# Attention heads on alternating partitions, and the first expert's weights loaded in place

**Profile.** The page is one execution under the profiler, slowest core; times in us unless marked ns, Lnnn a source line. Parts: engine busy times, 40 slices in busy tenths (PEclk is TensorE's granted clock), DMA queues, the critical chain, the costliest instruction groups (busy, mean ns, idle before and its releaser), DMA issues.

```text
span 1086.6 us, 16499 instructions
## 1 busy us (share of the span) xinstructions
PE 1000.0 (92%) x5904; PEld 817.4 (75%) x5905; DVE 471.7 (43%) x846; ACT 257.1 (24%) x405; POOL 174.0 (16%) x120
## 2 busy tenths in 40 slices
PE   4788783899999999998899999999999999999995
PEld 3677662688888888886678888888888888888884
DVE  6455554532222232222565454454554545445442
ACT  2233231112222112222122222222222222222220
POOL 2021022650008191000730010010000001001001
PEclk9888967899999999999899999999999999999999
DMA  9999954541113342120300010110100001001001
GB/s 215 230 264 295 278 205 150 182 165 48 39 39 116 126 139 103 39 77 19 126 1 16 24 39 1 40 39 1 40 10 29 5 33 39 0 0 39 1 1 39
DMA packets 29773, 88.26 MB, mean 81 GB/s; under 512 B 4512, under 2 KB 4512, under 8 KB 29728
## 3 DMA queue, kind: packets, MB, share of 16 engines
q1 hardware_dynamic: 15888, 47.18, 16.1%
q0 software_dynamic: 8736, 31.49, 8.4%
q10 hardware_dynamic: 5104, 8.98, 2.3%
HBM read 66.08 MB, written 21.54 MB: 81 GB/s over the span
## 4 chain that ended last, share of the span: by engine, by line
PE 81%; DMA 9%; DVE 3%; issue 2%; SPq 2%; ACT 1%; POOL 1%; ACTq 0%; DVEq 0%; POOLq 0%
PE duo L740 8%; PE duo L739 8%; PE duo L741 8%; DMA W_plain<-in_qk 8%; PE solo L643 4%; PE solo L645 4%; PE solo L644 4%; PE duo L629 4%; PE duo L627 4%; PE duo L628 4%; PE solo L747 4%; PE duo L749 4%; PE duo L747 4%; PE duo L748 4%; PE solo L749 4%; PE solo L748 4%
## 5 line engine op out<-in xcount | busy, mean ns | idle before, releaser
L739 PE MATMUL duo<-mem_r,W 128*128 128x512 f32 x384 | 154.3, 402 | 6.3 <-DVE mem L1237 6.3
L740 PE MATMUL duo<-mem_r,W 128*128 128x512 f32 x384 | 152.4, 397 | 0.0
L741 PE MATMUL duo<-mem_r,W 128*128 128x512 f32 x384 | 151.5, 394 | 0.0
L911 ACT ACTIVATE mem<-mem 128x512 f32<-128x512 f32 x96 | 60.7, 632 | 293.8 <-DVE mem L1232 293.8
L1232 DVE TENSOR_SCALAR mem<-duo 128x512 f32<-128x512 f32 x96 | 66.3, 691 | 132.2 <-PE duo L741 131.6
L496 POOL DMA_INDIRECT out<-staging,mem x24 | 23.4, 975 | 503.6 <-DVE staging L1223 498.9
L643 PE MATMUL solo<-W,mem_r 128*128 (+1 forms) x208 | 86.2, 415 | 18.8 <-DVE mem_r L1081 18.2
L1239 DVE TENSOR_TENSOR mem_r<-mem,mem_r 128x512 fp32r<-128x512 f32 x96 | 69.0, 719 | 66.9 <-ACT mem_r L913 66.9
L627 PE MATMUL duo<-W,mem_r 128*128 (+1 forms) x208 | 86.6, 416 | 5.2 <-DVE mem_r L1075 3.3
L913 ACT ACTIVATE mem_r<-mem 128x512 fp32r<-128x512 f32 x96 | 60.6, 632 | 127.9 <-DVE mem L1237 127.9
L739 PEld LDWEIGHTS duo<-mem_r,W 128*128 128x128 f32 x384 | 72.7, 189 | 24.1 <-issue 7.9
(11 more groups left out here) (180 smaller groups left out, 1578.8 us busy)
## 6 DMA issues: line engine op xcount, KB each, us to landing
W_plain<-in_qk SPq DMA_DIRECT2D x48, 384.0 KB, 9.5
W_plain<-in_v SPq DMA_DIRECT2D x48, 260.0 KB, 8.0
staging<-in_moe_w POOLq DMA_DIRECT2D x10, 1024.0 KB, 6.8
mem<-xs SPq DMA_DIRECT2D x27, 257.0 KB, 2.7
ys<-mem ACTq DMA_DIRECT2D x26, 256.5 KB, 3.7
mem<-ys SPq DMA_DIRECT2D x6, 1026.0 KB, 5.3
staging<-in_moe_w_in POOLq DMA_DIRECT2D x4, 1024.0 KB, 6.5
staging<-in_moe_w_out POOLq DMA_DIRECT2D x4, 1024.0 KB, 6.2
```

The costliest lines, as they stand in the source:

```text
L739: nc.tensor.matmul(psA[f % 2], w_in_at(0, kk, f), gxh[j][:, kk, :], start=(kk == 0), stop=False)
L740: nc.tensor.matmul(psA[f % 2], w_in_at(0, kk, f), gxl[j][:, kk, :], start=False, stop=False)
L741: done = nc.tensor.matmul(psA[f % 2], w_in_at(1, kk, f), gxh[j][:, kk, :], start=False, stop=(kk == KD - 1))
```

**Starting point.**

- median of 3 runs: 1091.11 us (1089.97 to 1092.53)
- profiled execution: its own time, its span: 1088.66 us, 1086.6 us
- TensorE busy: 1000.0 us, 92%
- VectorE, ScalarE, GpSimd busy: 471.7, 257.1, 174.0 us
- chain that ended last: PE 81%, DMA 9% (8% loads of qk)
- TensorE busy in 150 to 180, 180 to 210 us: 19.50 of 30, 15.15 of 30
- TensorE busy in 210 to 500 us: 100%

**Task.**

```python
# attention: 4 batches, 8 heads of 64, 768 positions; chunks of 32 see 16 to the left, 8 to the right, 8 memory keys
a = softmax(scale * q_c @ concat(mem_k, k_ctx).T);  out_c = a @ concat(mem_v, v_ctx)
x = out.transpose(0, 2, 1, 3).reshape(3072, 512)
# experts: 8, 512 -> 1024 -> 512
logits = x @ w_gate + modality_bias[modality_id]
e = argmax(logits);  gate = softmax(logits)[e]
x = gate * (relu(x @ w1[e]) @ w2[e])
# dense: 512 -> 2048 -> 512
h = x @ w_in
out = where(h > 0, h, exp(min(h, 0)) - 1) @ w_out
```

**Patch.** The heads of a pair go to even and odd partitions instead of the lower and upper 64: loads have a partition step of 2, whole sides are zeroed instead of the empty halves, each buffer's first load waits for its zeros, and the exponentials are written with the two heads interleaved. The order of SyncE's loads stays. The raw pieces of the first expert are loaded straight to the place where their low halves will be written, all four as soon as the expert is known: two from SyncE, two from GpSimd ahead of the last batch's scatter. The third piece's subtraction moves ahead of the last batch's ranks. The table work on VectorE is interleaved with the low halves of items 0 and 1, and item 1's layer 2 is done before item 2 starts.

```diff
-def w1_piece(w1, staging, e, n):
+def w1_piece(w1, to, e, n):
     per = KD // PIECES
-    return (staging[n % 2][:, :].rearrange("p (k f) -> p k f", k=per),
+    return (to.rearrange("p (k f) -> p k f", k=per),
             w1[bass.ds(e, 1), P * per * n:P * per * (n + 1), :].rearrange("o (k p) f -> p (o k) f", p=P))
...
-def w2_piece(w2, staging, e, n):
+def w2_piece(w2, to, e, n):
     per = KF // PIECES
-    return (staging[n % 2][:, :].rearrange("p (k f) -> p k f", k=per),
+    return (to.rearrange("p (k f) -> p k f", k=per),
             w2[bass.ds(e, 1), P * per * n:P * per * (n + 1), :].rearrange("o (k p) f -> p (o k) f", p=P))
...
-        def empty_halves(j):
-            return (qk_in[j][HD:P, 0:K_COLS], qk_in[j][0:HD, K_PITCH:K_PITCH + K_COLS],
-                    v_win[j][HD:P, 0, :], v_win[j][0:HD, 1, :])
+        def key_sides(j):
+            return qk_in[j][:, 0:K_COLS], qk_in[j][:, K_PITCH:K_PITCH + K_COLS]
...
             return RANK + HALF * (2 * (n // PIECES)) + PIECE * (n % PIECES)
+
+        def first_raw(n):
+
+            at = PIECE * (n % PIECES)
+            return raw[n // PIECES][:, at:at + PIECE]
...
                 j = g % NBUF
-                if g >= NBUF:
+                if g < NBUF:
+                    sp.wait_ge(keys_zero[j], 2)
+                else:
                     sp.wait_ge(scored, g - NBUF + 1)
-                sp.dma_start(qk_in[j][0:HD, 0:K_PITCH], qk[g, 0:HD]).then_inc(qk_loaded[j], 16)
-                sp.dma_start(qk_in[j][HD:P, K_COLS:K_COLS + K_PITCH], qk[g, HD:P]).then_inc(qk_loaded[j], 16)
-                if g >= NBUF:
+                for h in range(2):
+                    sp.dma_start(qk_in[j][h:P:2, K_COLS * h:K_COLS * h + K_PITCH], qk[g, HD * h:HD * h + HD]).then_inc(qk_loaded[j], 16)
+                if g < NBUF:
+                    sp.wait_ge(values_zero[j], 2)
+                else:
                     sp.wait_ge(summed, g - NBUF + 1)
-                sp.dma_start(v_win[j][0:HD, 0, :], v[g, 0:HD]).then_inc(v_loaded[j], 16)
-                sp.dma_start(v_win[j][HD:P, 1, :], v[g, HD:P]).then_inc(v_loaded[j], 16)
+                for h in range(2):
+                    sp.dma_start(v_win[j][h:P:2, h, :], v[g, HD * h:HD * h + HD]).then_inc(v_loaded[j], 16)
...
             sp.wait_ge(first_known, 2)
+            e = sp.value_load(first_expert[0:1, 0:1], min_val=0, max_val=E - 1)
+            for n in range(PIECES):
+                sp.dma_start(*w1_piece(w1, first_raw(n), e, n)).then_inc(first_staged[n], 16)
             for n in range(X_BUFS):
...
         def _(pool):
+            for h in range(2):
+                nc.gpsimd.memset(v_win[0][:, h, :], 0.0).then_inc(values_zero[0], 1)
+            for side in key_sides(2):
+                nc.gpsimd.memset(side, 0.0).then_inc(keys_zero[2], 1)
+            for h in range(2):
+                nc.gpsimd.memset(v_win[2][:, h, :], 0.0).then_inc(values_zero[2], 1)
             nc.gpsimd.memset(ident, 0.0).then_inc(pool_consts, 1)
...
             pool.wait_ge(pool_consts, 13)
-            for n, half in enumerate(empty_halves(2)):
-                nc.gpsimd.memset(half, 0.0).then_inc(zeros_set[1], 1)
-                pool.wait_ge(zeros_set[1], n + 1)
...
-                piece = w1_piece(w1, staging, e, n) if n < PIECES else w2_piece(w2, staging, e, n - PIECES)
+                to = staging[n % 2][:, :]
+                piece = w1_piece(w1, to, e, n) if n < PIECES else w2_piece(w2, to, e, n - PIECES)
                 pool.dma_start(*piece).then_inc(staged[n % 2], 16)
...
             e = pool.value_load(first_expert[0:1, 0:1], min_val=0, max_val=E - 1)
-            pool.wait_ge(split_done, 1)
-            stage(e, 2)
+            for n in range(PIECES):
+                pool.dma_start(*w2_piece(w2, first_raw(PIECES + n), e, n)).then_inc(first_staged[PIECES + n], 16)
             scatter(BATCH - 1)
-            pool.wait_ge(split_done, 2)
-            stage(e, 3)
...
                     pool.wait_ge(summed, N_TILES)
+                    pool.wait_ge(split_done, 2 * PIECES)
                 for n in range(2 * PIECES):
...
             pool.wait_ge(ends_known, 1)
-            pool.wait_ge(split_done, 2 * PIECES)
             for r in range(1, E):
...
                 for r in range(PAIRS):
-                    done = nc.tensor.transpose(psT[:, P * r:P * r + P], probs[g % 2][:, 2 * r:2 * r + 2, :].rearrange("p h k -> p (h k)"), ident)
+                    done = nc.tensor.transpose(psT[:, P * r:P * r + P], probs[g % 2][:, r, :, :].rearrange("p k h -> p (k h)"), ident)
                 done.then_inc(probs_turned, 1)
...
             layer2(0, 0, 0)
+            turn_h(1, 1)
+            layer2(1, 1, 0)
             turn_rows(2, 0, 1)
...
             items = items_of(pe)
-            item(2, 0, 1, before_rank=0)
+            rank = rank_of(2)
+            pe.wait_ge(split_done, 2 * PIECES * rank + PIECES)
+            pe.wait_ge(xh_ready, 3)
+            pe.wait_ge(xl_ready, 3)
+            layer1(0, offset_of(rank), 0)
+            layer1(0, offset_of(rank), 1)
+            turn_rows(3, 1, 1)
             with pe.Fori(1, N_ITEMS // 2 + 1) as m:
...
                     act.wait_ge(probs_turned, g - 1)
-                nc.scalar.activation(probs[g % 2], shifted[g % 2], ACT.Exp, scale=SCALE).then_inc(probs_ready, 1)
+                nc.scalar.activation(probs[g % 2].rearrange("p r k h -> p r h k"), shifted[g % 2].rearrange("p (r h) k -> p r h k", h=2),
+                                     ACT.Exp, scale=SCALE).then_inc(probs_ready, 1)
...
-                if n < 2:
-                    act.wait_ge(first_staged[n], 16)
-                else:
-                    act.wait_ge(staged[n % 2], 16)
+                act.wait_ge(first_staged[n], 16)
                 at = first_w_at(n)
-                nc.scalar.activation(W[:, at:at + PIECE], staging[n % 2][:, :], ACT.Copy).then_inc(split_high, 1)
+                nc.scalar.activation(W[:, at:at + PIECE], first_raw(n), ACT.Copy).then_inc(split_high, 1)
...
                     exponents(s + 1)
-                if s == FIRST_AT + 1:
-                    act.wait_ge(first_known, 2)
-                    first = act.value_load(first_expert[0:1, 0:1], min_val=0, max_val=E - 1)
-                    for n in range(2):
-                        act.dma_start(*w1_piece(w1, staging, first, n)).then_inc(first_staged[n], 16)
             copy_xT(N_TILES - 1)
...
             relu(1, 1, 1)
+            high_h(1)
             high_x(2, 0)
...
             store(0)
-            item(2, 0)
+            relu(2, 0, 0)
+            relu(2, 0, 1)
+            high_x(3, 1)
+            store(1)
             with act.Fori(1, N_ITEMS // 2 + 1) as m:
...
             s.link(nc.vector.memset(warm, 0.0))
-            for j in range(2):
-                for half in empty_halves(j):
-                    nc.vector.memset(half, 0.0).then_inc(zeros_set[0], 1)
+            for side in key_sides(0):
+                nc.vector.memset(side, 0.0).then_inc(keys_zero[0], 1)
+            for side in key_sides(1):
+                nc.vector.memset(side, 0.0).then_inc(keys_zero[1], 1)
+            for h in range(2):
+                nc.vector.memset(v_win[1][:, h, :], 0.0).then_inc(values_zero[1], 1)
             s.link(nc.vector.memset(chosen, 0.0))
...
                 at = first_w_at(n)
-                if n < 2:
-                    dve.wait_ge(first_staged[n], 16)
-                else:
-                    dve.wait_ge(staged[n % 2], 16)
+                dve.wait_ge(first_staged[n], 16)
                 dve.wait_ge(split_high, n + 1)
-                nc.vector.tensor_tensor(W[:, at + HALF:at + HALF + PIECE], staging[n % 2][:, :],
+                nc.vector.tensor_tensor(W[:, at + HALF:at + HALF + PIECE], first_raw(n),
                                         W[:, at:at + PIECE].bitcast(F32), ALU.subtract).then_inc(split_done, 1)
...
             tag(BATCH - 1)
+            low_w(2)
             take_ranks(BATCH - 1)
             place(BATCH - 1)
-            low_w(2)
             low_x(1, 1)
...
             nc.vector.tensor_scalar(live[:, 0:1], end_rest[:, E - 1:E], tiles_first, None, ALU.add).then_inc(live_known, 1)
+
+            low_h(0)
+
             c.link(nc.vector.tensor_tensor(end_e, end_rest, not_first, ALU.mult))
...
-            low_h(0)
-
             c.link(nc.vector.tensor_tensor(at_rank, over_ranks(rank_e), rank_id, ALU.is_equal))
...
+
+            low_h(1)
...
             low_x(2, 0)
-            item(2, 0)
+            low_x(3, 1)
+            take_y(1, 1)
             with dve.Fori(1, N_ITEMS // 2 + 1) as m:
...
         with ExitStack() as plain:
-            W_plain, mem = (plain.enter_context(nc.sbuf_tensor(name, [P, n], F32)) for name, n in (("W_plain", 4 * PART), ("mem", MEM_COLS)))
+            parts = [plain.enter_context(nc.sbuf_tensor(f"W_plain{n}", [P, cols], F32)) for n, cols in enumerate((RANK, HALF, HALF, HALF, HALF))]
```

(18 more changed lines are left out.)

**Outcome.** Change in run time: -2.7%.

The changed kernel takes 1061.54 us (median of 4 runs, 1058.07 to 1063.95) against 1091.82 us for the kernel before: a ratio of 0.9731, 95% interval 0.9704 to 0.9759. The profiled execution took 1058.07 us, with a span of 1056.3 us, 30.3 us less than before.

What follows compares the result with a forecast made beforehand. The prediction took loads at about 235 GB/s, limited by half-width partitions, to hold the kernel up to 147 us, with TensorE work after. Sum: 1091 - 27 (attention) - 15 (early weights, layer 2) = 1049 us, range 1033 to 1071.

Steps and rivals of the forecast that it cites:

- The main cause: Attention loads: filling 64 neighbouring partitions limits them to about 235 GB/s; even and odd partitions spread each load over the whole width.
- Attention: 27 us net forecast: Attention stage: some 29 us of TensorE waiting go, less about 2 us for zeroing at the start, net 27 us.
- waiting for qk: TensorE's 34.3 us of waits for query and key loads: some 29 us go, at about 4.2 us a tile.
- 2 us back for the zeroing: Start of the kernel: whole-width zeroing ahead of the first load costs about 2 us.
- Early weights, tables and layer 2: Way to item 2: early weight pieces bring pads, rows and item 2 12 us earlier; with layer 2, net 15 us.
- the pad writes: Before item 2: all four weight pieces loaded early end the last split near 170.5 us, so pads go 12 us earlier.
- this crowding: Way to slower, about 1099 us: later slots and four weight loads crowding the last rows cost 5 us more than early weights return.
- layer 2 of item 1: Hole before item 2: these 24 matmuls, about 6 us, move in at full use if tables among the splits don't delay them.
- item 3's rows: Way to item 2 and after: 1 us taken back from the gain for these rows.
- a split that stands earlier: Before the last slots: a 2.29 us split now stands there, so 2 us are taken back.
- The rival in the forecast: Attention loads: one queue of 64-row requests sets the rate, only the second part remains, about 1077 us; no chance of its own.

**Why the prediction was right in its main cause and too large in its sum.**

The forecast was 1049 us, range 1033 to 1071, a gain of 42 us; 1061.5 us was measured, a gain of 30.3. The main cause was named: each attention load filled 64 neighbouring partitions, and that width, not the queue or the size of the requests, set the rate. From 10 to 52 us, before any scatter, the loads moved 232 GB/s in the kernel before and 324 GB/s in the changed one. With only the partitions put back they ran at 232 GB/s again and the kernel took 1085.7 us; with only the partitions changed (and the zeroing and waits that they need) the loads of the kernel before ran at 325 GB/s and it fell from 1092.8 to 1070.7 us. That is 22 of the 30 us.

The Trainium skill, SBUF — State Buffer, section "Door 1: The DMA port swizzle", says that a load's rate depends on how many of 16 ports its partitions reach, that partitions 0 to 63 reach half of them, and gives about 218 and 436 GB/s as the limits of half and all. The trace agrees with that rule in the order of the rates: about 235 GB/s with the halves, which is a little above the page's figure for half the ports and stands in its place here, 370 to 440 GB/s for the weights written across all partitions, and mostly 280 to 430 GB/s for loads on every other partition.

**Attention: 27 us net forecast, 24.4 us measured.** The last attention matmuls end at 120.6 instead of 145.0 us. The forecast let 29 of the 34.3 us of waiting for qk go, at a pace of 4.2 us a tile, and took 2 us back for the zeroing. That term was sized too large: 11.1 of the 34.3 us are the first two tiles' waits for their first data (7.3 and 3.8 us), and these are still 10.2 us (8.3 and 1.9). From the third tile on, 23.2 us of waiting fell to 7.7; the two longest waits left, 3.8 and 2.1 us, end at 94.8 and 64.7 us, and the loads waited for were issued (84.4 and 56.2 us) in between a scatter's six requests. The pace from the second tile's scores to the last one's is 4.6 us a tile, before 5.6.

That the sum still came within 3 us is partly luck. TensorE's idle time fell by only 16.4 us; the other 8.6 us are matmuls that ran faster, at a granted clock of 0.97 instead of 0.90, for which the forecast had no term. With the partitions alone changed the idle time fell by as much, 17.0 us, and the busy time by 5.0 us, at a clock of 0.92.

A small limit that was hidden behind the loads came out: when a batch of six tiles ends, VectorE's routing stands between two tiles' work. The chain of the changed kernel (start us, us, what) has it at each of the three batches; L579 are a tile's products with the values, L998 its division, L979 and L983 the next tile's row maximum and subtraction, L546 the transposes of its exponentials:

```profile
72.83 1.07 PE duo L579 x32
...
74.44 0.69 DVE mem L998
...
77.46 0.70 DVE mem L979
78.19 0.70 DVE mem L983
...
79.63 0.66 PE solo L546 x4
```

Between the end of one tile's division (75.13) and the next tile's row maximum (77.46) lie 2.3 us of routing on 48 columns; 2.3 us also at 46 to 49 us. TensorE has other work meanwhile: its own waits for the exponentials that follow come to 2.0 us in all. The zeroing, forecast at 2 us, was priced about rightly: the first load is issued at 3.48 instead of 0.97 us, and with the halves put back the first scores came 2.3 us and the end of attention 3.2 us later than before (148.2). With wide loads it is paid back by the second tile (its scores at 12.14, before at 13.04 us).

**Early weights, tables and layer 2: 15 us net forecast, 6 to 9 us measured** (30.3 less 24.4 in the profiles, 5.9 us; 7.1 us in the medians with the partitions put back, where the zeroing's 3.2 us are already taken off; 9.2 us from the median with the partitions alone, 1070.7, to the changed kernel). This is the step that failed, in three places:

- The forecast had the last split end, and the pad writes (rows that fill up each expert's last item) go out, 12 us earlier. Counted from the end of attention, the pad writes begin after 30.2 instead of 37.8 us, 7.6 us earlier. The first item's rows were late: their transposes follow attention's end by 13.4 us, before by 6.2 us (line below). The four weight pieces, 4 MB, went out 9 to 11 us before them; with the two w2 pieces held back until the rows had landed the gap was 8.7 us, and item 2 started 50.9 instead of 56.3 us after the end of attention. So this crowding, which the forecast named only on its way to a slower kernel and for the last rows, is the largest part of the shortfall that a run shows.
- The forecast had the rows and item 2 come 12 us earlier with the pads. The pad writes took 16.8 us from first issue to landing, before 11.5 us: they now overlap the last batch's scatter, issued from 147.9 to 156.5 us, their issues lie further apart, and the last landed in 6.60 us, before in 3.04 us (line below). That the scatter is the cause fits the traces but was not tested alone. So item 2 starts 56.3 us after attention's end instead of 58.9: 2.6 us of the 12 are left.
- The forecast had layer 2 of item 1, about 6 us, fill the hole before item 2, and took back 1 us for item 3's rows and 2 us for a split that stands earlier. From item 2's first matmul to the end it is 879.3 us, before 882.7: 3.4 us. Item 3's rows are turned only when item 2's layer 1 is done, with nothing between, and TensorE waits 1.81 us for their low part. The granted clock is 0.82 and 0.86 in the first 22 us from item 2 on, where before it was 0.86 for 12.5 us and then 1.00.

The two lines of the kernel before that the first two points rest on, the turning of the first item's rows (timeline) and the last pad write (chain):

```profile
151.19 1.08 PE L611 MATMUL solo<-mem 128*128 128x128 f32 x4 [0.61 <-DMA mem<-xs]
```

```profile
191.23 3.04 DMA xs<-mem
```

The rival in the forecast, that requests on one queue set the rate, was priced at 1077 us. It is refuted by the run that put back nothing but the partitions: queue, number and size of the requests stayed, and the rate fell from 324 to 232 GB/s.

**What to carry to other kernels.**

When two operands must lie on different partitions, let each load step over the whole width instead of filling one half: the same 48 loads of 384 KB landed in 5.5 instead of 9.5 us. Before a load is moved forward, look at what shares the DMA engines at its new time: here the w2 pieces, requested at 118.5 us and first split at 142.2 us, delayed rows that were needed at once; with these pieces requested behind them the rows landed in 2.72 instead of 6.39 us. When a wait is written down as a gain, take off what the first tiles must wait for in any kernel. Work brought off a slow chain is worth the distance to the next limit, so count the second-latest arrival (here the scatter behind the pads) before a gain is written down.

**What the runs showed of the hardware.**

- Loads of 64 rows of 4 to 6 KB from one queue go at 232 GB/s to neighbouring partitions and at 324 GB/s to every second one (means of 10 to 52 us, no scatter), with the loads otherwise the same.
- The mean busy share of the DMA engines in attention was 1.00 with the halves and 0.91 with every second partition; a busy share of 1.00 did not tell that the same loads could go faster. The GB/s line did.
- TensorE's busy time in attention fell by 8.6 us for the same matmuls, in a stretch in which it waited less: the granted clock was 0.97 instead of 0.90 (1.00 is the 2.4 GHz level). Idle time alone does not account for the clock: with the partitions alone TensorE idled as little (10.9 of 112 us, against 11.5 of 109) at 0.92.
